# Two expert layers in one block, with the second layer's routing made in two passes

### What does this kernel compute?

```python
def _attn_ref(q, k, v, a_re, a_im):              # B, H, S, D = 4, 8, 768, 48
    ...                                          # complex decay per step, state S += k v^T, y = q . Re(S)

def _moe_ref(x, w_gate, w1, w2):                 # N, D, E, F = 3072, 384, 8, 1024
    logits = x @ w_gate
    expert_idx = np.argmax(logits, axis=1)
    probs = softmax(logits)                      # with + 1e-09 in the denominator
    gate_w = probs[np.arange(N), expert_idx]
    for e in range(E):
        mask = expert_idx == e
        if not mask.any():
            continue
        h = np.maximum(x[mask] @ w1[e], 0.0)
        out[mask] = gate_w[mask, None] * (h @ w2[e])
    return out

def _moe2_ref(x, modality_id, w_gate, modality_bias, w1, w2):
    logits = x @ w_gate + modality_bias[modality_id]
    ...                                          # the rest as in _moe_ref, with weights of its own

def reference(**kwargs):                         # x: [3072, 384], float32
    x = _attn_ref(...).transpose(0, 2, 1, 3).reshape(3072, 384)
    x = _moe_ref(x, ...)
    return _moe2_ref(x, ...)
```

### What does the change do?

Layer one keeps a stage for its routing. The experts of both layers then run in one block, and the routing of layer two is placed between their slots:

- The logits of layer two stay on the chip in slot order, not in the scattered rows. Each slot of layer one adds its bias to them. The modality of a token travels through the first routing's table, coded with the token's number.
- Pass one: after 22 slots of layer one (EARLY), those tokens are routed, but only into whole tiles of 128 for each expert. Pass two: when layer one is done, all other tokens are routed and put behind, in reverse order of experts, each expert with its last tile part full. Slots 0 to 7 (WHOLE) of layer two run from the table of pass one, the others from the table of pass two.
- The two filling steps have 22 and 31 columns instead of one with 24, each column one fp32 matmul of the program.
- Weights are loaded from a list of the used experts, by an address that is in a register. Position k of the list goes to buffer k % 2. An expert in both passes stands in the list twice and is loaded twice.
- `x_dram[1]` is filled with zeros at the start of the block, 4.7 MB, and GpSimd waits for that after its first three gathers.
- The slots at the ends of the layers are unrolled; engines that meet an unused slot raise the counters that it would have raised.

```diff
+BUFFERS = 2
+WHOLE = 8
+EARLY = 22
+def expert_layers(nc, x_dram, w1s, w2s, weights, tables, const, w_gate, bias):
+    ...
+    BASE = (0, NSLOT + 1)
+    LOADS = (0, 4)
+    STATIC = ((0, 20), (WHOLE, 28))
+    ...
+        def slots(eng, L, slot, unused, hook):
+            first, last = STATIC[L]
+            def one(n, i, j):
+                e = eng.value_load(tab(L, n)["expert"][0:1, bass.ds(n, 1)], min_val=0, max_val=4 * E)
+                ...
+                    with eng.If(e >> 4):
+                        if unused is not None:
+                            unused(L, n, ahead)
+                    with eng.Else():
+                        slot(L, n, i, j, e)
+            for n in range(first):
+                hook(L, n)
+                one(n, n // DEEP, n % DEEP)
+            ...
+            with eng.Fori(first // DEEP, last // DEEP) as i:
+                for j in range(DEEP):
+                    one(i * DEEP + j, i, j)
+            for n in range(last, NSLOT):
+                hook(L, n)
+                one(n, n // DEEP, n % DEEP)
...
+            @block.sync
+                def load(L, table, k, held_by, held_layer):
+                    b = k % BUFFERS
+                    listed = sp.value_load(table["list"][0:1, k:k + 1], min_val=0, max_val=2 * E)
+                    with sp.If(listed & E):
+                        sp.wait_ge(w_loaded[b], 32 * (k // BUFFERS + LOADS[L]))
+                        before = sp.value_load(held_by, min_val=0, max_val=NSLOT)
+                        sp.wait_ge(slot_done, count(before - 1 + BASE[held_layer], credit=2))
+                        sp.sem_inc(granted, 1)
+                        load_listed(sp, weights, b, listed & (E - 1), w1s[L], w2s[L])
+                ...
+                sp.wait_ge(blank_made, 1)
+                sp.dma_start(x_dram[1].rearrange("(p r) d -> p r d", p=P), blank[:].to_broadcast([P, N // P, DX]))\
+                    .then_inc(blanked, 16)
+                ...
+                for k in range(BUFFERS, E):
+                    load(0, t0, k, t0["ends"][0:1, k - 2:k - 1], 0)
+                sp.wait_ge(ready, 1)
+                early, late = tables[1]
+                for k in range(E):
+                    load(1, early, k, early["ends"][0:1, k - 2:k - 1] if k > 1 else t0["last"][0:1, k:k + 1],
+                         int(k > 1))
+                sp.wait_ge(ready, 2)
+                for k in range(2 * E):
+                    load(1, late, k, late["ends"][0:1, k - 2:k - 1] if k > 1 else t0["last"][0:1, k:k + 1],
+                         int(k > 1))
...
+            @block.gpsimd
+                def hook(L, n):
+                    if (L, n) == (0, 27):
+                        pool.wait_ge(ready, 1)
+                        for j in range(DEEP):
+                            pool.wait_ge(scattered[0][j], until(j, EARLY))
+                        for j in range(AHEAD):
+                            gather(1, j, j)
+                    if (L, n) == (1, WHOLE - AHEAD):
+                        pool.wait_ge(ready, 2)
+                        ...                      # and for every scatter of layer one
+                for j in range(AHEAD):
+                    gather(0, j, j)
+                nc.gpsimd.memset(blank[:], 0.0).then_inc(blank_made, 1)
+                route.prepare(pool)
+                pool.wait_ge(blanked, 16)
+                for L in range(2):
+                    slots(pool, L, slot, None, hook)
...
+            @block.vector
+                def slot(L, n, i, j, e):
+                    ...
+                    if L == 0:
+                        dve.wait_ge(y_ready, count(m, credit=2))
+                        dve.wait_ge(logit_made, count(n - 1, credit=2))
+                        for k in range(E):
+                            last = nc.vector.scalar_tensor_tensor(
+                                out=terms[:, k], in0=y[L][:, j], scalar=1.0, in1=wg[:, k], op0=ALU.mult,
+                                op1=ALU.mult, accum_out=eight[:, k:k + 1])
+                        last.then_inc(eight_made, 1)
+                        dve.wait_ge(eight_made, count(n))
+                        nc.vector.tensor_tensor(logit[:, bass.ds(n, 1)].rearrange("p t e -> p (t e)"), eight[:],
+                                                bias_of[:, bass.ds(n, 1)].rearrange("p t e -> p (t e)"), ALU.add)\
+                            .then_inc(logit_made, 1)
+                def hook(L, n):
+                    if (L, n) == (0, EARLY):
+                        dve.wait_ge(logit_made, EARLY + 2)
+                        route.choose(dve, 0, EARLY, tables[0][1]["void"], False)
+                    if (L, n) == (0, 24):
+                        route.gates(dve, 1, 0, EARLY)
+                        route.spread(dve, 1, True, 0)
+                        route.hots(dve, 1, EARLY, True)
+                        route.order(dve, tables[1][0], 0, False)
+                    if (L, n) == (0, 26):
+                        route.lists(dve, 1, tables[1][0], 0, False, ready)
+                    if (L, n) == (1, 0):
+                        dve.wait_ge(logit_made, NSLOT + 2)
+                        route.choose(dve, EARLY, NSLOT, tables[0][1]["void"], True)
+                    if (L, n) == (1, 2):
+                        ...                      # gates, spread, hots, order for NSLOT columns
+                    if (L, n) == (1, 5):
+                        route.lists(dve, 2, tables[1][1], 1, False, ready)
...
+            @block.tensor
+                def unused(L, n, ahead):
+                    m = n + BASE[L]
+                    pe.wait_ge(turned, count(m, credit=2))
+                    pe.wait_ge(slot_done, count(m - 1, credit=2))
+                    if ahead:
+                        pe.sem_inc(turned, 1)
+                    pe.sem_inc(h_done, NB)
+                    pe.sem_inc(slot_done, 1)
+                def hook(L, n):
+                    if (L, n) == (0, 24):
+                        route.count_chosen(pe, 1)
+                    if (L, n) == (0, 26):
+                        route.fill(pe, 1, EARLY, 0)
+                    if (L, n) == (1, 2):
+                        route.count_chosen(pe, 2)
+                    if (L, n) == (1, 5):
+                        route.fill(pe, 2, NSLOT, len(route.chunks(EARLY)))
+                    if (L, n) == (1, WHOLE):
+                        pe.wait_ge(ready, 2)
...
-        route_stage(nc, const["logit"], const["token"], None, table, const, "r0_", first_experts)
-        expert_stage(nc, x_dram[0], w1_1, w2_1, x_dram[1], table, const, "e0_", weights, 0,
-                     lambda sp: load_expert(sp, weights, 0, w1_2, w2_2), w_gate_2, bias, modality)
-        route_stage(nc, const["logit"], const["token"], x_dram[1], table, const, "r1_",
-                    lambda sp: load_expert(sp, weights, 1, w1_2, w2_2))
-        expert_stage(nc, x_dram[1], w1_2, w2_2, out, table, const, "e1_", weights, 1)
+        first_route(nc, const, modality, first, first_experts)
+        expert_layers(nc, (x_dram[0], x_dram[1], out), (w1_1, w1_2), (w2_1, w2_2), weights, tables, const,
+                      w_gate_2, bias)
```

More of the change, by code:

```diff
@@ new lines, in make_table @@
+def make_table(t_, name, nslot, E):
+    return {
+        "of": t_.sb(name + "of", [P, nslot], I32),
+        "to": t_.sb(name + "to", [P, nslot], I32),
+        "gate": t_.sb(name + "gate", [P, nslot]),
+        "void": t_.sb(name + "void", [P, nslot]),
+        "modality": t_.sb(name + "modality", [P, nslot], I32),
+        "list": t_.sb(name + "list", [1, 2 * E], I32),
+        "ends": t_.sb(name + "ends", [1, 2 * E], I32),
+        "last": t_.sb(name + "last", [1, 2], I32),
+        "expert": t_.sb(name + "expert", [1, nslot], I32),
+        "scatters": t_.sb(name + "scatters", [1, SLOTS_DEEP], I32),
+        "gathers": t_.sb(name + "gathers", [1, SLOTS_DEEP], I32),
+    }
@@ L901, in _ @@
             def _(sp):
[L902 to L907, removed]
+                rows = modality.bitcast(I32).rearrange("(i p j z) -> j p i z", p=HALF, j=2, z=2)
+                for j in range(2):
+                    sp.dma_start(ids[j * HALF:(j + 1) * HALF], rows[j]).then_inc(ids_loaded, 16)
@@ L925, in _ @@
+                pool.wait_ge(coded, 2)
+                route.scale_token(pool, 1, T)
             @block.tensor
             def _(pe):
[L927 to L940, removed]
+                route.count_chosen(pe, 1)
+                route.fill(pe, 1, T, 0)
@@ L960, in _ @@
[L960 to L974, removed]
@@ L1014, in _ @@
-                for k in range(HOTS):
-                    at = slice(k * NT // HOTS, (k + 1) * NT // HOTS)
-                    nc.vector.tensor_tensor(row_hot[:, at],
-                                            const["row"][:].unsqueeze(1).to_broadcast([P, NT // HOTS, P]),
-                                            part[:, 0, at].unsqueeze(2).to_broadcast([P, NT // HOTS, P]),
```

(193 more changed lines are left out.)

649 lines of the change are left out of this document (390 added, 259 removed).

### What did one profiled run look like?

The page is one execution under the profiler, slowest core; times in us unless marked ns, Lnnn a source line. Parts: engine busy times, 40 slices in busy tenths (PEclk is TensorE's granted clock), DMA queues, the critical chain, the costliest instruction groups (busy, mean ns, idle before and its releaser), DMA issues. The chain is left out here.

```text
span 997.0 us, 18107 instructions
## 1 busy us (share of the span) xinstructions
PE 858.7 (86%) x6036; PEld 709.7 (71%) x6037; DVE 402.2 (40%) x949; ACT 297.8 (30%) x472; POOL 292.2 (29%) x335
## 2 busy tenths in 40 slices
PE   1369999988995399999999999961799999999995
PEld 0258788877894388778878877841678778878873
DVE  7678487695834534334434434436100000000000
ACT  6957686875441011111111111100011111111110
POOL 6563745646000311222221221211212212212221
PEclk9879999997998699999999999995799999999998
DMA  9144454822223604141341341404141110111110
GB/s 278 39 127 107 117 123 102 211 53 48 50 56 120 255 25 158 40 159 63 119 166 41 149 150 53 153 28 130 34 156 40 40 32 32 46 32 32 40 40 23
DMA packets 118838, 91.34 MB, mean 92 GB/s; under 512 B 94941, under 2 KB 109317, under 8 KB 118657
## 3 DMA queue, kind: packets, MB, share of 16 engines
q1 hardware_dynamic: 111552, 69.36, 23.6%
q0 software_dynamic: 7232, 21.26, 6.7%
HBM read 76.35 MB, written 15.45 MB: 92 GB/s over the span
## 5 line engine op out<-in xcount | busy, mean ns | idle before, releaser
L1297 PE MATMUL e_ps_h<-e_x_t,all_w 128*128 128x128 f32 x2592 | 302.1, 277 | 0.0
L1297 PEld LDWEIGHTS e_ps_h<-e_x_t,all_w 128*128 128x128 f32 x2592 | 297.4, 194 | 0.7 <-issue 0.7
L1306 PE MATMUL e_ps_y<-all_w,e_h 128*128 128x384 f32 x864 | 287.6, 487 | 0.0
L1306 PEld LDWEIGHTS e_ps_y<-all_w,e_h 128*128 128x128 f32 x864 | 160.4, 191 | 99.9
L1241 DVE TENSOR_SCALAR e_y<-e_ps_y,all_gate 128x384 f32<-128x384 f32 x54 | 33.3, 617 | 452.9 <-PE e_ps_y L1306 452.9
L1228 ACT ACTIVATE e_h<-e_ps_h 128x512 f32<-128x512 f32 x108 | 64.5, 597 | 235.7 <-PE e_ps_h L1297 235.7
L1218 ACT COPY e_x_t<-e_ps_x 128x384 f32<-128x384 f32 x56 | 26.8, 478 | 313.0 <-PE e_ps_x L1285 313.0
L1246 DVE SCALAR_TENSOR_TENSOR e_terms<-e_y,e_wg 128x384 f32<-128x384 f32 x232 | 113.4, 553 | 1.0
L1202 POOL DMA_INDIRECT x_dram<-e_y,e_to x29 | 30.0, 1036 | 227.8 <-DVE e_terms L1246 227.8
L1202 POOL DMA_INDIRECT out_dram<-e_y,e_to x25 | 25.9, 1036 | 193.7 <-DVE e_y L1241 193.7
L1185 POOL DMA_INDIRECT e_x<-x_dram,e_of x59 | 62.8, 1064 | 47.9 <-POOL e_of L1182 47.9
(11 more groups left out here) (178 smaller groups left out, 946.3 us busy)
## 6 DMA issues: line engine op xcount, KB each, us to landing
all_w<-in_moe_w_dram SPq DMA_DIRECT2D x22, 1536.0 KB, 9.7
at_re<-in_a_re_dram SPq DMA_DIRECT2D x12, 384.0 KB, 3.7
at_im<-in_a_im_dram SPq DMA_DIRECT2D x12, 384.0 KB, 4.7
at_q<-in_q_dram SPq DMA_DIRECT2D x12, 384.0 KB, 5.0
at_k<-in_k_dram SPq DMA_DIRECT2D x12, 384.0 KB, 5.0
at_vb<-in_v_dram SPq DMA_DIRECT2D x24, 192.0 KB, 3.3
at_vs<-in_v_dram SPq DMA_DIRECT2D x48, 96.0 KB, 3.0
x_dram<-at_x SPq DMA_DIRECT2D x48, 96.0 KB, 2.2
```

Of the source, the lines that this page charges most:

```text
L1297: last = nc.tensor.matmul(ps_h[f // FB][:, f % FB * P:(f % FB + 1) * P], w1_sb[:, b, c, f * P:(f + 1) * P], x_t[:, j % 2, c], start=(c == ...
L1306: last = nc.tensor.matmul(ps_y[j % 2][:, 0:DO], h[:, f], w2_sb[:, b, f], start=(f == 0), stop=(f == FC - 1))
```

### What were the times without the change?

| what | value |
|---|---|
| median of 3 runs | 997.96 us (993.02 to 1000.52) |
| the profiled execution, its own time | 998.65 us |
| its span in the profile | 997.0 us |
| mean granted TensorE clock | 0.938 |
| TensorE matmul busy | 858.7 us (86%) |
| VectorE busy | 402.2 us (40%) |
| slots in the two layers (scatters of L1202) | 29 and 25 |
| weight transfers (L1055, L1057) | 22 of 1,536 KB |
| DMA | 91.34 MB, mean 92 GB/s |

### What was expected?

TensorE was taken to set the pace in both expert layers, at 10.85 us a slot. Terms: 998 - 49 + 12 + 5 + 3 + 5 + 3 = 977 us; predicted 976 us, range 960 to 994.

### Faster or slower?

| | before | after |
|---|---|---|
| median | 998.04 us (4 runs, 993.02 to 1000.52) | 983.06 us (4 runs, 982.84 to 985.6) |
| span of the profiled execution | 997.0 us | 981.2 us |
| mean granted TensorE clock | 0.938 | 0.957 |
| DMA moved | 91.34 MB | 102.41 MB |

What follows compares the result with a forecast made beforehand.

Steps and rivals of the forecast that it cites:

- 49 us at most to win: Between the expert layers: the crossing costs 320.3 - 271.3 = 49.0 us of TensorE time, all saved if the layers join seamlessly.
- Two fillings on TensorE's path, 12 us: Filling steps of the second routing: 22 + 31 columns, two passes each, add an estimated 12 us on TensorE.
- VectorE's chain beside the slots costs nothing: Second routing, arg-max to expert table, 19.2 us before: slack and TensorE's two PSUM buffers should cover it; nothing charged.
- A longer first routing, 3 us: Routing ahead of layer one: longer with its list, still exposed, adds 3 us.
- The seam, 5 us: Passage from layer one to layer two: two unused slots and an unhidden transpose and copy, put at 5 us.
- The zero fill, 5 us: Start of the joined expert block: 4.7 MB of zeros hold back the fourth gather, adding 5 us.
- The reloads of experts, 3 us: Layer two: each late expert is loaded again just ahead of one or two slots, adding 3 us of waiting.
- The rival of the forecast: TensorE stalls 20 us each at zeros, seam and reloads, clock falls: about 1,024 us; slower by over 1% had 0.07.

### Why was the prediction right in sum, and where its steps missed?

The forecast was 976 us within 960 to 994, faster; measured were 983 us, 0.986 of the kernel before. The main cause is the one it named: before, TensorE stood nearly still for 49 us between the two layers, because the second routing, some 19 us of VectorE's chain with drained scatters ahead of it and gathers behind, could begin only when layer one was stored. In the changed kernel the chain runs beside full-speed products. With pass one of the routing moved behind layer one, and nothing else edited, the kernel took 1008.5 us, slower than the 998 us of before: the overlap is the whole gain. Of the 49 us, 33.2 were spent again elsewhere in the profiled execution, where the forecast had 28.

- **49 us at most to win: right.** The stretch between the last products of the two layers was 320.3 us before and is 292.1 now, for 25 slots at 10.85 us, 271.25 us; 20.9 us of the 49 are left.
- **Two fillings on TensorE's path, 12 us: right.** They lengthened their slots by 4.9 and 6.9 us, with 0.4 us for the counting: 12.2 us.
- **VectorE's chain beside the slots costs nothing: right.** Its first pass ran in three parts between VectorE's own work for the slots, from 596.5 to 598.8, from 618.0 to 636.4 and from 647.7 to 649.2 us, and in neither layer was a slot behind the first longer than 10.85 us but those with the filling or the counting.
- **A longer first routing, 3 us: right.** The first product of layer one came 2.5 us later, in an execution whose attention ended 0.6 us earlier, so 3.1 us are added.
- **The seam, 5 us: the step that failed most; it measured 13.7 us.** The seam is what the passage from layer one to layer two takes beyond the slots' own 10.85 us. Two unused slots and one transpose were counted, but not what it costs TensorE's sequencer, the part that reads its instructions, to pass over the unrolled body of a slot with nothing queued behind which to hide. TensorE waited 3.69 us in the branch over the last unused slot and 3.61 us in the next, which chooses the weight buffer; the clock stood at half into the first slot, which took 2.0 us more for it. Without the code of the two unused slots the seam was 3.1 us and the kernel took 973.4 us. The weight transfer that starts 0.3 us after layer one's last product makes it worse: with that transfer held back by one slot, the two branches took 2.29 and 1.43 us. The Trainium skill ("Runtime: NRT & Kernel Launch", Instruction fetch mechanics) says that a taken branch to code outside the stretch that is loaded must wait until its page has been fetched by DMA; the two long branches are in line with that. The Trainium skill ("DMA: Bandwidth & Descriptors", Queues, rings and completion order) also says that a DMA engine takes turns between its queues packet by packet; the shorter branches without the weight transfer are in line with that. One packet of 16 KB of the queue that moves instructions starts inside each of the two long branches and inside neither of the two shorter ones, and the profile does not tell for which engine it is; no run separated the fetch itself from the rest of such a branch.
- **The end of the kernel, not in the forecast: 4.8 us more.** When a block ends, GpSimd drains, and that took 4.97 us behind 60 indirect DMAs, 4.40 us behind 53, 9.31 us behind 113: about 0.083 us for each. Joining the blocks did not save the drain that stood between the layers, it moved it to the end. With one more drain midway the last took 3.17 us, and the kernel ended 13.6 us after its last product in place of 16.5; there TensorE, still passing over unused slots, had become the last. With the counters of those slots gone as well, and the code of layer one's two unused slots, it was 10.4 us and the kernel took 966.5 us.
- **The zero fill, 5 us: it cost nothing.** GpSimd was released at 366.4 us and issued the fourth gather at 367.6; TensorE began slot 2, where it needs it, at 374.4 and without a wait. The three gathers ahead covered it.
- **The reloads of experts, 3 us: they cost nothing.** Two more experts were loaded in layer two than before, the last at 889 and 922 us, and the slots there kept to 10.85 us.

So two terms were too high by 8 us in all, and two too low or left out by 13.5 us. They cancelled in part and left the sum of 977 us some 6 us short; that it came so near was luck in these four terms, while the gain itself came by the way that was forecast. The rival of the forecast had 20 us of stall at each of the zeros, the seam and the reloads. At the zeros and the reloads there was none; the seam did stall TensorE and its clock fell, for 13.7 us, but at branches and not at the routing.

### What carries over to other kernels?

When a serial stage is hidden under the stages beside it, look next at the first instructions behind the joint. A skipped body of unrolled code is not free on an engine whose queue has run empty, and here, with the weight transfer beside it and the lower clock behind it, it cost 10.6 us, while no data was late. Removing a barrier moves what the barrier held, such as GpSimd's drain, to the next one, so look for a place where that engine has time; and when two engines reach the end one just behind the other, shortening one alone shows little.

### What did the runs show of the hardware that had not been expected?

- A compare-and-branch of TensorE's sequencer took 0.17 to 0.23 us at the median, and 1.4 to 3.7 us at and just behind the skipped code between the layers; the higher figures, 3.61 and 3.69 us, with 3 MB of weights arriving at some 400 GB/s. Without that code the branch that had taken 3.61 us took 0.35 us beside the same weights.
- GpSimd's drain at the end of a block grows with the indirect DMAs since the drain before: 4.40, 4.97 and 9.31 us behind 53, 60 and 113. That is 0.083 us for each, and a drain with none before it took 0.04 us. A drain placed in the middle of the work took 7.46 us behind 75, of which 1.2 us were a scatter that had not ended, and left 3.17 us behind 38 for the last.
- TensorE's granted clock fell to 0.50, the lower of its two levels (1.2 and 2.4 GHz), soon after the last product of layer one and came back some 4 us into the first slot of layer two. Without the unused code TensorE paused for at most 1.31 us at a time there, and the first slot's 48 matmuls took 5.60 us, nearly full speed.
